# Attention start: the first pair of heads split over three engines, cumulative sums moved within SBUF, loads on two queues, and identity products on TensorE in the first steps

**Profiler page.** The page is one execution under the profiler, slowest core; times in us unless marked ns, Lnnn a source line. Parts: engine busy times, 40 slices in busy tenths (PEclk is TensorE's granted clock), DMA queues, the critical chain, the costliest instruction groups (busy, mean ns, idle before and its releaser), DMA issues.

```text
span 1283.1 us, 23378 instructions
## 1 busy us (share of the span) xinstructions
PE 1240.1 (97%) x7318; PEld 1074.9 (84%) x7319; DVE 504.5 (39%) x926; ACT 516.8 (40%) x1188; POOL 365.8 (29%) x406
## 2 busy tenths in 40 slices
PE   6999999789999999999999999899999999999998
PEld 5777787577888888888888888799999989999997
DVE  6788887746050506060605080522231311313211
ACT  5788888654343333433333334312122121121211
POOL 2224442005344545354535463301010100100000
PEclk7899999879999999999999999999999999999999
DMA  5533232235151664242333411302010100100000
GB/s 103 180 70 72 67 72 57 102 125 142 37 176 53 209 217 149 74 147 89 123 108 104 135 45 41 116 1 68 8 50 26 43 33 1 50 25 1 26 1 25
DMA packets 100359, 101.71 MB, mean 79 GB/s; under 512 B 70129, under 2 KB 70129, under 8 KB 100273
## 3 DMA queue, kind: packets, MB, share of 16 engines
q1 hardware_dynamic: 85168, 64.64, 17.1%
q0 software_dynamic: 7344, 20.87, 5.9%
q10 hardware_dynamic: 7792, 15.47, 3.2%
HBM read 80.06 MB, written 22.73 MB: 80 GB/s over the span
## 4 chain that ended last, share of the span: by engine, by line
PE 86%; DVE 6%; issue 4%; ACT 3%; DMA 1%; DVEq 0%; POOL 0%; ACTq 0%; POOLq 0%
PE PB L1545 10%; PE PB L1544 10%; PE PB L1543 10%; PE PD L1543 9%; PE PD L1545 9%; PE PD L1544 9%; PE PA L1543 4%; PE PA L1545 4%; PE PA L1544 4%; PE PC L1396 3%; PE PC L1578 3%; ACT xtok L880 2%; PE PB L1440 2%; DVE probT L1036 2%; PE PB L1442 1%
## 5 line engine op out<-in xcount | busy, mean ns | idle before, releaser
L1249 DVE CAST WX<-raw 128x1024 fp32r<-128x1024 f32 x56 | 58.5, 1044 | 272.7 <-DMA raw<-in_moe_w 272.7
L1292 DVE TENSOR_TENSOR gv<-sig,PB 128x384 f32<-128x384 f32 x72 | 39.9, 555 | 299.9 <-PE PB L1545 290.7
L731 POOL TENSOR_TENSOR hsTl<-hsT,hsTh 128x512 fp32r<-128x512 f32 x84 | 124.1, 1499 | 108.6 <-ACT hsT L935 108.6
L1543 PE MATMUL PB<-WX,xsTh 128*128 x344 | 137.5, 400 | 1.5 <-POOL xsTl L722 1.5
L1543 PE MATMUL PD<-WX,hsTh 128*128 x336 | 135.2, 402 | 0.0
L1545 PE MATMUL PB<-WX,xsTl 128*128 x344 | 134.9, 392 | 0.0
L1544 PE MATMUL PB<-WX,xsTh 128*128 x344 | 134.6, 391 | 0.0
L1545 PE MATMUL PD<-WX,hsTl 128*128 x336 | 131.6, 392 | 0.0
L1544 PE MATMUL PD<-WX,hsTh 128*128 x336 | 130.9, 390 | 0.0
L973 ACT ACTIVATE sig<-PA 128x384 f32<-128x384 f32 x72 | 35.4, 492 | 188.1 <-PE PA L1545 188.1
L978 ACT ACTIVATE gvh<-gv 128x384 fp32r<-128x384 f32 x72 | 37.9, 526 | 159.9 <-DVE gv L1292 157.6
(11 more groups left out here) (245 smaller groups left out, 2681.3 us busy)
## 6 DMA issues: line engine op xcount, KB each, us to landing
raw<-in_moe_w SPq DMA_DIRECT2D x28, 1024.0 KB, 5.2
y_d<-ys ACTq DMA_DIRECT2D x43, 256.0 KB
out<-fin SPq DMA_DIRECT2D x18, 256.0 KB, 2.2
qin<-in_q SPq DMA_DIRECT2D x32, 128.0 KB, 2.4
kin<-in_k SPq DMA_DIRECT2D x32, 128.0 KB, 2.5
vin<-in_v SPq DMA_DIRECT2D x32, 128.0 KB, 2.4
raw<-in_moe_w ACTq DMA_DIRECT2D x4, 1024.0 KB, 12.4
x_d<-xtok SPq DMA_DIRECT2D x16, 256.0 KB, 2.0
```

Of the source, the lines that this page charges most:

```text
L731: nc.gpsimd.tensor_tensor(hsTl[:, cols], hsT[:, cols], hsTh[:, cols].bitcast(F32), ALU.subtract).then_inc(hTl_done, 1)
L1249: nc.vector.tensor_copy(high, source).then_inc(w_high, 1)
L1292: nc.vector.tensor_tensor(gv[:, :], sig[:, :], PB[:, 512 * (f % 2):512 * (f % 2) + GN], ALU.mult).then_inc(gv_done, 1)
L1543: pe.matmul(acc, hi, w_hi, start=first, stop=False)
```

**Old kernel.**

- Time, median of 3: 1283.97 us (1282.68 to 1285.23)
- The profiled execution's own time: 1284.95 us
- Its span in the trace: 1283.1 us
- PE busy: 97% of the span
- DVE, ACT, POOL busy: 39%, 40%, 29%
- Steps 0 to 5 of the attention: up to about 46 us
- All steps of the attention: up to about 236 us

**Reference program.**

```python
batch, n_heads, seq, head_dim = (4, 8, 576, 64)
scale = 1.0 / np.sqrt(D)
scores = scale * np.matmul(q, k.transpose(0, 1, 3, 2))
causal = np.triu(np.ones((S, S), dtype=bool), k=1)
s_pos = np.maximum(s, 0.0)
cum = np.cumsum(s_pos, axis=-1)
bias = -(cum[:, :, :, None] - cum[:, :, None, :])
scores = np.where(causal, -1000000000.0, scores + np.minimum(bias, 0.0))
scores = scores - np.max(scores, axis=-1, keepdims=True)
attn = np.exp(scores)
attn = attn / (np.sum(attn, axis=-1, keepdims=True) + 1e-09)
return np.matmul(attn, v).astype(np.float32)
```

**Patch.**

- **First pair.** Steps 0 and 1 of ACT and DVE are merged: head 0's queries and keys, then head 1's. ACT writes only the `high` parts (4 instructions instead of 8); POOL makes the second copies, as in all later pairs (`first_heads`).
- **Sums.** The sums of heads 0 and 1 go by DMA from `cums` straight to `K2[0]` (issued by ACT) and `K2[1]` (by SP), two DMAs of one row each. The heads behind them still go over `cum_d`.
- **Ones.** DVE writes them for two `Q2` buffers; POOL writes the other two, after its copies.
- **Zeroing.** POOL waits for the sums (`ncum_ready` 4) before its paddings, and zeroes `glog`, `noi` and `Wg` after its copies.
- **Loads.** ACT's queue issues the keys of pairs 0 and 1, SP's the queries. SP issues pair 1's queries after the scan and pair 2 before the values of pair 0. The 12 small loads go behind the loop, after pair 15.
- **Identity products.** The opening has 8 instead of 10. Seven stand behind the keys of pair 0, and in steps 2 to 4 they stand where a stage has no head yet: 11 in step 2, 1 in step 3, 5 in step 4.

```diff
-BUSY = (10, 28, 12)
+BUSY = (8, 28, 12)
+def is_start(g, u):
+    return isinstance(g, int) and 4 * g + u < 5
...
 # SP
-            load_qk(0, 0)
+            load(sp, qd, qin, 0, 0, q_loaded)
+            sp.wait_ge(ncum_ready, 2)
+            load(sp, qd, qin, 1, 1, q_loaded)
             sp.wait_ge(ncum_ready, 4)
+            for n in range(2):
+                sp.dma_start(K2[1][64 + n:65 + n, :].bitcast(F32), cums[1:2, n, :].bitcast(F32)
+                             ).then_inc(first_cums[1], 16)
             sp.dma_start(cum_d[:, :, :], cums[:, :, :].bitcast(F32)).then_inc(cums_stored, 16)
-            load_qk(1, 1)
+            load_qk(2, 0)
             sp.wait_ge(zeroed, 1)
             load_v(0, 0)
...
             load_qk(PAIRS - 1, 1)
+            sp.wait_ge(zeroed, 2)
 # POOL
+            pool.wait_ge(ncum_ready, 4)
...
+            def first_heads():
+                for x in range(2):
+                    pool.wait_ge(qh_done, x + 1)
+                    nc.gpsimd.tensor_copy(Q2[x][0:64, 0:S], Q1[x][0:64, 0:S].bitcast(F32)).then_inc(q2_done, 1)
+                    pool.wait_ge(kh_done, x + 1)
+                    nc.gpsimd.tensor_copy(K1[x][64:P, :], K1[x][0:64, :].bitcast(F32)).then_inc(k1_done, 1)
+                pool.wait_ge(k1_done, 2)
+                for i in (2, 3):
+                    nc.gpsimd.memset(Q2[i][64:66, :].bitcast(F32), 1.0).then_inc(ones_set, 1)
...
 # ACT
+            load(act, kd, kin, 0, 0, q_loaded)
             nc.scalar.preload_act_table_set("natural_log_exp_and_others")
+            load(act, kd, kin, 1, 1, q_loaded)
+            act.wait_ge(ncum_ready, 4)
+            for n in range(2):
+                act.dma_start(K2[0][64 + n:65 + n, :].bitcast(F32), cums[0:1, n, :].bitcast(F32)
+                              ).then_inc(first_cums[0], 16)
...
-                        if is_first_pair(g_, u):
-                            nc.scalar.activation(Q2[i][0:64, 0:S], src, ACT.Copy, scale=SCALE).then_inc(q2_done, 1)
...
-                if u % 2 == 0:
+                if is_first_pair(g_, u):
+                    if u == 0:
+                        for x in range(2):
+                            high(x)
+                            high(x, 1)
+                elif u % 2 == 0:
...
 # DVE: the same order with low(x), low(x, 1)
-            for i in range(4):
+            for i in range(2):
                 nc.vector.memset(Q2[i][64:66, :].bitcast(F32), 1.0)
...
 # PE
                         turn_pair(kin[u // 2], k_turned, PC)
+                        keep_busy(7)
...
+                        if isinstance(hs_, int) and hs_ < 2:
+                            pe.wait_ge(first_cums[hs_], 32)
+                        else:
+                            pe.wait_ge(cum_loaded[i], 16 * g_)
...
                 def turn_probs(j):
                     if hp is None:
+                        if is_start(g_, u) and hs_ is not None:
+                            keep_busy((j + 1) // 2)
                         return
...
                     if pair is not None:
                         weigh(g_, u, pair, j)
+                    elif is_start(g_, u) and hs_ is not None:
+                        keep_busy((j + 1) // 2)
```

More of the change, by code:

```diff
@@ L338, in program @@
         zeroed = sem("zeroed")
+        ones_set = sem("ones_set")
+        first_cums = [sem(f"first_cums{i}") for i in range(2)]
         q_loaded = [sem(f"q_loaded{i}") for i in range(2)]
@@ L489, in copy_turned, with load @@
             copy(probT[i][:, TURNED_AT[j]:TURNED_AT[j] + w], PC[:, 512 * n:512 * n + w]).then_inc(done, 1)
+        def load(engine, dram, tile, r_, pp, loaded):
+            for u in range(2):
+                engine.dma_start(tile[pp][:, 0:QT - 1, u, :],
+                             dram[2 * r_ + u, 0:P * (QT - 1), :].rearrange("(t p) d -> p t d", p=P)
+                             ).then_inc(loaded[pp], 16)
+            if isinstance(r_, int):
+                last = dram[2 * r_:2 * r_ + 2, P * (QT - 1):S, :].rearrange("u p d -> p u d")
+            else:
+                last = dram[bass.ds(2 * r_, 2), P * (QT - 1):S, :].rearrange("u p d -> p u d")
+            engine.dma_start(tile[pp][0:ROWS[-1], QT - 1, :, :], last).then_inc(loaded[pp], 16)
         @block.sync
@@ L494, in _ @@
             sp.dma_start(s_in[:, :], s.rearrange("b h s -> (b h) s")).then_inc(s_loaded, 16)
[L496 to L506, removed]
@@ L531, in _ @@
[L531 to L535, removed]
             parts = ((w1, 0, DC, F, w1_loaded), (w2, W1C, FC, DM, w2_loaded))
@@ L556, in _ @@
             load_qk(PAIRS - 1, 1)
+            sp.wait_ge(zeroed, 2)
+            for u in range(2):
+                for n, w in enumerate((w_gate, w_noise)):
+                    sp.dma_start(Wg[64 * u:64 * u + 64, :, 2 * E * u + E * n:2 * E * u + E * n + E],
+                                 w.rearrange("(c u d) e -> u d c e", u=2, d=D)[u]).then_inc(side_loaded, 16)
+            nb = noise.rearrange("(b s) e -> b s e", b=B)
+            for b in range(B):
+                sp.dma_start(noi[:, b, 0:QT - 1, :],
+                             nb[b, 0:P * (QT - 1), :].rearrange("(t p) e -> p t e", p=P)).then_inc(side_loaded, 16)
+                sp.dma_start(noi[0:ROWS[-1], b, QT - 1, :], nb[b, P * (QT - 1):S, :]).then_inc(side_loaded, 16)
             load_v(PAIRS - 3, 1)
@@ L629, in _ @@
                 nc.gpsimd.memset(Q2[i][0:64, S:KPAD].bitcast(F32), 0.0)
[L630 to L633, removed]
-            pool.wait_ge(zeroed, 1)
-            pool.wait_ge(cums_stored, 16)
+            for p_ in prob:
+                nc.gpsimd.memset(p_[QT - 1][:, S:KPAD], 0.0)
+            for tile in vin:
+                nc.gpsimd.memset(tile[:, QT - 1, :, :], 0.0)
+            nc.gpsimd.memset(rs[:, :, :], 1.0).then_inc(zeroed, 1)
+            pool.wait_ge(zeroed, 1)
+            def first_heads():
[7 more added lines that the diff above has]
+                    nc.gpsimd.memset(Q2[i][64:66, :].bitcast(F32), 1.0).then_inc(ones_set, 1)
+                pool.wait_ge(ones_set, 2)
+                nc.gpsimd.memset(glog[:, :, :], 0.0)
+                nc.gpsimd.memset(noi[:, :, :, :], 0.0)
+                nc.gpsimd.memset(Wg[:, :, :], 0.0).then_inc(zeroed, 1)
+                pool.wait_ge(zeroed, 2)
+                pool.wait_ge(cums_stored, 16)
             def one_step(g_, u, early=False):
@@ L653, in one_step @@
                         nc.gpsimd.tensor_copy(Q2[i][0:64, 0:S], Q1[i][0:64, 0:S].bitcast(F32)).then_inc(q2_done, 1)
-                    elif not is_first_pair(g_, u):
+                    else:
                         pool.wait_ge(kh_done, h + x)
@@ L803, in copy, with high @@
                                     lambda o_, i_: nc.scalar.activation(o_, i_, ACT.Copy))
-                def high(x):
+                def high(x, u=u):
                     if hq is None:
@@ L1016, in one_step, with low @@
                 hq, hs_, hp, pair = stages(g_, u)
-                def low(x):
+                def low(x, u=u):
                     if hq is None:
@@ L1065, in early_high @@
                     nc.vector.tensor_copy(high, source).then_inc(w_high, 1)
-                if u % 2 == 0:
+                if is_first_pair(g_, u):
+                    if u == 0:
+                        for x in range(2):
+                            low(x)
+                            low(x, 1)
+                elif u % 2 == 0:
                     least(0)
```

27 lines of the change are left out of this document (9 added, 18 removed).

**Estimate beforehand.** PE, busy for 97% of the span, was taken as the bound. 3.7 us from an earlier first mask plus 6.9 from the clock make 10.6, so 1283.97 becomes 1273.4 us; range 1271.0 to 1279.5, the forecast's own bounds 1271.0 to 1276.2.

**After the run.** Change in run time: -0.6%.

| | before | after |
|---|---|---|
| Time, median of 5 each on the same chip | 1282.68 us (1281.46 to 1285.23) | 1275.98 us (1274.41 to 1277.16) |
| Ratio, 95% interval | | 0.994 (0.9927 to 0.9953) |
| The profiled execution's own time, its span | 1284.95, 1283.1 us | 1277.16, 1275.4 us |
| First mask of head 0 | 14.73 us | 11.92 us |
| Stretches of steps 2 to 5 | 6.66, 8.67, 7.91, 8.71 us | 5.49, 6.32, 7.92, 6.34 us |

The kernel became 6.7 us faster by the medians, 0.6%; 10.6 had been forecast, as 1273.4 within 1271.0 to 1279.5. The range holds the measured time. Between the two profiled executions the gain is 7.7 us: it stands at 9.0 at the last head of the attention, 3.3 of it are lost behind the attention, and 2.0 are added near 1050 us, where a wait of PE in before is missing in the changed kernel, for which the prediction had no term.

The account below looks back on a forecast made before the run.

Parts of the forecast that it names:

- Clamp: DVE's clamp of s at the start: some 0.5 us instead of 2.35 with POOL's zeroing behind the sums, gain 1.84.
- Two queues issue them sooner; I price that at nothing.: Loads of the first queries and keys: no gain, covered by the opening's products; start at most 0.4 us later if late.
- the first part: Chain on DVE up to the first mask: mask at 11.0 instead of 14.73, gain 3.7 us, bounds 2.0 to 4.0.
- Head 0's inputs: Before the first scores: ready at 9.4, after two of DVE's four `low`; late row DMAs cost at most 0.9 us.
- The clock in steps 2 to 5: PE at full clock there: 5.5 + 19.5 = 25.0 us against 31.95, gain 6.9, bounds 8.0 and 6.0, or nothing.
- I expect the clock to hold: PE stays at 2.4 GHz through steps 2 to 5; step 2 takes 5.5 us, steps 3 to 5 take 6.49 each.
- Rival (a): Clock rises but falls again in step 3: gain only 4.9 to 5.9 us, or 1278.5; chance 0.18.
- one part in eight of a steady pace: PE's work in step 3: lacks 12 value products, 0.8 us or one part in eight of the regular stretches' work.
- The seven products: Behind pair 0's keys: 1.7 us at 2.4 GHz, fitting before the scores; 3.2 at 1.2 GHz, making the mask 1.0 later.
- Queues: Reordered loads, the 12 small ones behind pair 15, and POOL's DMAs: cost nothing; 7.4 us with the small loads' cover gone.
- I allow 1 us either way: Second low-clock stretch around 250 us: falls at other moments of its work, since all is earlier; 1 us either way.
- Nothing in the diff alters what follows: Behind the start, PE is the bound and would start everything earlier by the microseconds gained at the start.

Follow-up runs that it names:

- pool_early: The changed kernel without POOL's wait for the sums, so it zeroes its paddings early as before the change: 1276.72 us, ratio 0.9944.
- all_three: The changed kernel with the edits of more_fill, start2 and late_fill together: 1270.75 us, ratio 0.9898.
- over_dram: The changed kernel with the sums of heads 0 and 1 read back over DRAM by POOL's queue: 1276.97 us, ratio 0.9946.
- start2: The changed kernel with all four row DMAs on SP, none on ACT; an edit to ACT's table load did nothing: 1274.07 us, ratio 0.9923.
- more_fill: The changed kernel with 2 more identity products in step 2 and 3 more in each of steps 3 and 4: 1273.47 us, ratio 0.992.
- seven: The changed kernel without identity products in steps 2 to 4, keeping the 7 behind the keys: 1281.61 us, ratio 0.9978.
- no_fill: The changed kernel without identity products behind the keys and in steps 2 to 4; the opening keeps its 8: 1280.19 us, ratio 0.997.
- side_back: The changed kernel with the 12 small loads back ahead of the loop, behind the values of pair 0: 1274.39 us, ratio 0.9924.
- late_fill: The changed kernel with 32 identity products for 28 ahead of block 0's rows, 6 for 12 behind, 7 between blocks 0 and 1: 1272.81 us, ratio 0.9911.

**Why the prediction was near, and where it was off.**

- **Clamp.** Forecast 0.5, measured 0.45; its cause is shown by pool_early. Right.
- **"Two queues issue them sooner; I price that at nothing."** This was the wrong step of the first part. s landed 0.49 us later, beside the keys' loads, and the sums were ready at 6.44 instead of 6.0. PE's transposes waited for the queries until 6.39 instead of starting at 5.95. ACT's issues of the two rows took 0.63 each and ended behind 7.7. The first `high` was late by 0.86, where the prediction had allowed 0.4 for late loads, and the first mask by 0.92. Measured 2.8 us instead of 3.7, inside the bounds of 2.0 to 4.0. In all_three, with the rows on SP and the full clock already at 5.2, it came at 10.90, near the forecast.
- **Head 0's inputs.** Its first scores started at 10.56, at once behind DVE's second `low`, with the rows already there: nothing waited for `first_cums`. Right; over_dram gives 1.6 us as the price of reading them back over DRAM ahead of POOL's copies.
- **The clock in steps 2 to 5.** Forecast 25.0 us, measured 26.07. "I expect the clock to hold" failed in one step of four, by 1.6 us; steps 3 and 5 were 0.15 shorter than the regular pace. With no fall (pool_early, start2, more_fill) the four take 24.4. So 5.9 us instead of 6.9, with the mechanism as forecast: without the products within the steps it is 0.8 (seven) or 3.7 (no_fill). Rival (a) was half right: the clock did fall again, for one step instead of three. The fall came behind the gaps at the end of step 3, which the prediction had priced at one part in eight of a steady pace (measured: PE busy for 2.50 of the last 3.41 us). They did not decide it alone, as pool_early and start2 have the same step order and no fall.
- **The seven products.** They fitted in front of the scores (1.95 us from 7.93) and are worth nothing by themselves.
- **Queues.** Cost nothing, by the trace and by side_back. Right.
- **"I allow 1 us either way" around 250 us.** This was the term most out of size: 3.3 us were lost there in the profiled execution. "Nothing in the diff alters what follows" was true of the instructions, not of their time, since two fixed numbers of identity products and one wait sit where the clock's falls decide. late_fill supports it.
- **The wait near 1050 us.** The prediction has no term for it. Its going is worth 2.0 us of the 7.7, and it goes with the products in steps 2 to 4.

The sum as measured: 2.8 + 6.2 (steps 2 to 5 and 0.3 behind them) - 3.3 + 2.0 (the wait) = 7.7 us of span. 1275.98 lies within the forecast's own bounds (1271.0 to 1276.2), but by luck: the loss behind the attention was larger than those bounds allowed, and the 2.0 us made up for a part of it. The forecast was also counted from 1283.97 and before now measured 1282.68, so in the gain, 6.7 us against 10.6, the miss is larger than in the time. Without the 2.0 us the time would have been near 1278, which the range held only because it reached to rival (a). What stays open: what decides in which step, if any, the clock falls, what PE waits for near 1050 us, and why that wait is missing with the products.

**What to carry to other kernels.**

When PE's clock is what the start pays for, products in the gaps of the working steps are the edit to try first: 24 identity products gave by themselves almost what the whole change gave (0.9948 against 0.994), of which 2.0 us in the profile came from the missing wait and not from the first steps. A gain at the start has to be followed to the next place where a fixed number of filling products stands before a DMA or a ready stage: they end early at full clock, cost twice at half clock, and in the profiled execution a third of a gain of 9 us was lost there. Setting them anew for the new timing belongs to the change.

**What the runs showed of the hardware.**

- Transposes alone raised the granted clock, at 5.9 us, as early as products do (5.2 to 8.5 us).
- A DVE instruction of 0.45 us took 1.32 beside 1.0 us of POOL's memsets and 2.35 beside 2.0 us of them; DVE's own memsets were not slowed (two in 1.27 us beside POOL's, four in 2.61 alone).
- By the trace's clock records the first rise came between 5.2 and 8.5 us, with nearly the same work in front of it; one fall of 3.4 us costs a step 1.5 to 1.6 us. The clock fell behind stretches in which PE had no single wait over 0.8 us (the changed kernel at 24.3 us).
- A small load that is issued first landed 0.2 to 0.5 us later in the kernels in which a second queue starts large loads beside it (the clamp starts at 3.06 to 3.34 in the eleven with two queues, at 2.82 to 2.85 in the two with one); no run changes the queues alone.
- The issue of a DMA of weights on ACT's queue takes 0.4 to 0.5 us mostly, and 1.12 to 1.74 once in four in 8 of the 13 profiles; it stops the engine behind it for that time.
